# Experts' first product with the weight slices stationary instead of the tokens

**Profiler page.** The page is one execution under the profiler, slowest core; times in us unless marked ns, Lnnn a source line. Parts: engine busy times, 40 slices in busy tenths (PEclk is TensorE's granted clock), DMA queues, the critical chain, the costliest instruction groups (busy, mean ns, idle before and its releaser), DMA issues.

```text
span 839.1 us, 13702 instructions
## 1 busy us (share of the span) xinstructions
PE 791.8 (94%) x4674; PEld 677.9 (81%) x4675; DVE 518.0 (62%) x1093; ACT 416.0 (50%) x991; POOL 303.0 (36%) x235
## 2 busy tenths in 40 slices
PE   3789999999999999999999999939999999999995
PEld 3578888888888888888898899837888888888883
DVE  4856665567555765576557334366676767767752
ACT  5578876656765676567666554523113223123000
POOL 4358743324332433343323221624325053253100
PEclk9999999999999999999999999959999999999998
DMA  9851111112110211021101200419363635634110
GB/s 321 278 172 41 36 36 36 35 35 74 35 35 24 83 38 36 18 73 36 36 17 40 101 0 1 139 63 334 130 206 102 230 113 189 223 113 163 51 38 25
DMA packets 33460, 78.78 MB, mean 94 GB/s; under 512 B 3744, under 2 KB 4544, under 8 KB 33408
## 3 DMA queue, kind: packets, MB, share of 16 engines
q1 hardware_dynamic: 18064, 36.38, 13.6%
q10 hardware_dynamic: 12224, 31.46, 10.8%
q0 software_dynamic: 3120, 10.26, 3.1%
HBM read 65.71 MB, written 12.37 MB: 93 GB/s over the span
## 4 chain that ended last, share of the span: by engine, by line
PE 88%; ACT 4%; DVE 3%; issue 2%; DMA 1%; POOL 1%; SPq 0%; DVEq 0%; POOLq 0%; ACTq 0%
PE acc L403 23%; PE ps_h L388 23%; PE ps_h L513 14%; PE acc L532 14%; PE ps_s L354 3%; PE acc L521 2%; PE misc L372 2%; PE ps_s L365 2%; PE misc L421 2%; PE misc L502 1%; ACT ps_s L620 1%; PE misc L414 1%; ACT ps_h L620 1%; DMA mask_sb<-in_masks 1%; ACT u_sb L635 1%
## 5 line engine op out<-in xcount | busy, mean ns | idle before, releaser
L1045 POOL TENSOR_TENSOR g_lo<-u_sb,g_hi 128x384 fp32r<-128x384 f32 x96 | 97.0, 1010 | 293.9 <-DVE g_hi L784 293.7
L388 PE MATMUL ps_h<-xT_hi,w_hi 128*128 128x384 f32 x384 | 133.9, 349 | 1.3 <-DVE xT_lo L767 1.3
L388 PE MATMUL ps_h<-xT_lo,w_hi 128*128 128x384 f32 x384 | 130.2, 339 | 0.0
L388 PE MATMUL ps_h<-xT_hi,w_lo 128*128 128x384 f32 x384 | 130.1, 339 | 0.0
L631 ACT ACTIVATE u_sb<-u_sb 128x384 f32<-128x384 f32 x96 | 50.3, 524 | 155.4 <-DVE u_sb L773 155.4
L403 PE MATMUL acc<-w_hi,g_hi 128*128 128x512 f32 x288 | 119.7, 416 | 2.0 <-ACT rows L646 1.1
L403 PE MATMUL acc<-w_lo,g_hi 128*128 128x512 f32 x288 | 113.1, 393 | 0.0
L403 PE MATMUL acc<-w_hi,g_lo 128*128 128x512 f32 x288 | 112.8, 392 | 0.0
L773 DVE TENSOR_SCALAR u_sb<-ps_h 128x384 f32<-128x384 f32 x96 | 53.5, 557 | 93.3 <-PE ps_h L388 93.3
L1083 POOL TENSOR_TENSOR w_lo<-stage,w_hi 128x1024 f32 (+1 forms) x32 | 75.7, 2395 | 34.7 <-ACT w_hi L581 25.0
L581 ACT ACTIVATE w_hi<-stage 128x1024 f32 (+1 forms) x32 | 31.6, 1048 | 109.0 <-issue 91.1
(11 more groups left out here) (166 smaller groups left out, 1638.5 us busy)
## 6 DMA issues: line engine op xcount, KB each, us to landing
stage<-in_w ACTq DMA_DIRECT2D x32, 512.0 KB, 4.9
stage<-in_pack SPq DMA_DIRECT2D x44, 352.0 KB, 2.9
stage_w<-in_w ACTq DMA_DIRECT2D x28, 512.0 KB, 4.1
x_row<-dispatched_x SPq DMA_DIRECT2D x22, 258.0 KB
w_loaded<-in_w_in SPq DMA_DIRECT2D x8, 512.0 KB, 7.5
w_loaded<-in_w_out SPq DMA_DIRECT2D x8, 512.0 KB, 5.0
dispatched_x<-x2T SPq DMA_DIRECT2D x8, 258.0 KB, 5.4
stage_w<-in_w SPq DMA_DIRECT2D x4, 512.0 KB, 6.6
```

Source lines behind the costliest of these rows:

```text
L388: mm = pe.matmul(ps_h[f % 2][:, 0:CHUNK], w[:, o:o + P], x[:, c % 2, k, :], start=(k == 0 and w is w_hi and x is xT_hi), stop=(k == KD - 1 ...
L1045: nc.gpsimd.tensor_tensor(g_lo[:, n % RING, :], u_sb[:, n % RING, :], g_hi[:, n % RING, :].bitcast(F32), ALU.subtract).then_inc(g_lo_done, 1)
```

**Old kernel.**

| What | Value |
|---|---|
| Median of 3 timed runs (lowest, highest) | 842.98 us (841.63, 845.3) |
| Span of the profiled execution, first to last instruction | 839.1 us |
| TensorE matmuls busy | 791.8 us, 94% |
| TensorE weight loads busy (they overlap the matmuls) | 677.9 us, 81% |
| VectorE / ScalarE / GpSimd busy | 62% / 50% / 36% |
| TensorE's share of the chain that ended last | 88% |
| Granted TensorE clock, 580 to 820 us | 1.00 |

**Reference program.**

```python
logits = x @ w_gate                      # x: 2304 x 512
e_idx = np.argmax(logits, axis=1)
...
for e in range(E):                       # 8 experts
    mask = e_idx == e
    h = np.maximum(x[mask] @ w1[e], 0.0) # w1[e]: 512 x 1024
    ye = h @ w2[e]                       # w2[e]: 1024 x 512
    out[mask] = gate_w[mask, None] * eom[mask, e, None] * ye
```

**Patch.** The first product's operands change places. Before, a 128x128 slice of x was stationary and 512 columns of w1 moved, 24 matmuls a tile. Now a 128x128 slice of w1 is stationary and the 128 tokens of x move, 96 matmuls a tile, and the result comes out with the hidden index on the partitions, as the second product needs it. The 8 transposes of the hidden values go, and VectorE splits them from `he` in SBUF. `e1_done` counts halves, the relu of a half begins when that half is done, and TensorE waits for the relu of the tile before ahead of a first product.

```diff
@@ -504,22 +503,19 @@
 
             def first_product(t, parity):
                 pe.wait_ge(xe_hi_done, t + 1)
-                for half in range(2):
+                pe.wait_ge(relu_done, t + 1)
+                for f in range(FE // P):
+                    to = ps_h[f // 4][:, f % 4 * P:(f % 4 + 1) * P]
                     for x, w in ((xe_hi, w_hi), (xe_hi, w_lo), (xe_lo, w_hi)):
-                        if half == 0 and x is xe_lo:
+                        if f == 0 and x is xe_lo:
                             pe.wait_ge(xe_ready, t + 2)
                         for k in range(KD):
-                            o = parity * SET * PIECE + k * PIECE + half * 512
-                            mm = pe.matmul(ps_h[half][:, :], x[:, k * P:(k + 1) * P], w[:, o:o + 512],
+                            o = parity * SET * PIECE + k * PIECE + f * P
+                            mm = pe.matmul(to, w[:, o:o + P], x[:, k * P:(k + 1) * P],
                                            start=(k == 0 and x is xe_hi and w is w_hi),
                                            stop=(k == KD - 1 and x is xe_lo))
-                mm.then_inc(e1_done, 1)
-
-            def transpose_hidden(t):
-                pe.wait_ge(relu_done, t + 1)
-                for k in range(FE // P):
-                    mm = pe.transpose(acc[1 + k // 4][:, (k % 4) * P:(k % 4 + 1) * P], he[:, k * P:(k + 1) * P], ident[:, :])
-                mm.then_inc(th_done, 1)
+                    if f % 4 == 3:
+                        mm.then_inc(e1_done, 1)
 
             def second_product(t, e, parity):
                 pe.wait_ge(w2_lo, KD * e + KD)
@@ -538,14 +534,12 @@
                 first_product(t + 1, nxt)
                 transpose_x(t + 2)
                 second_product(t, e, own)
-                transpose_hidden(t + 1)
 
             pe.wait_ge(counts_read, 1)
             transpose_x(0)
             pe.wait_ge(w1_lo, KD)
             first_product(0, 0)
             transpose_x(1)
-            transpose_hidden(0)
             pe.wait_ge(table_ready, 1)
             def expert(e, own, last):
                 tiles = pe.value_load(table[0:1, bass.ds(e, 1)], min_val=1, max_val=N // P)
@@ -711,7 +705,7 @@
 
             def expert_weights(e, more):
                 base = act.value_load(table[0:1, bass.ds(e + NE - 1, 1)], min_val=1, max_val=N // P + NE)
-                act.wait_ge(e1_done, base)
+                act.wait_ge(e1_done, base + base)
                 w1_hi(e)
                 act.wait_ge(e2_done, base)
                 w2_hi(e)
@@ -961,18 +955,20 @@
                 nc.vector.tensor_tensor(xe_lo[:, :], misc[:, :], xe_hi[:, :].bitcast(F32), ALU.subtract).then_inc(xe_ready, 1)
 
             def relu(t):
-                dve.wait_ge(e1_done, t + 1)
+                dve.wait_ge(heT_ready, 2 * t + 2)
                 for half in range(2):
+                    dve.wait_ge(e1_done, 2 * t + half + 1)
                     ins = nc.vector.tensor_scalar(he[:, half * 512:(half + 1) * 512], ps_h[half][:, :], 0.0, None, ALU.max)
                 ins.then_inc(relu_done, 1)
 
             def hidden_tile(t):
-                dve.wait_ge(th_done, t + 1)
+
+                dve.wait_ge(relu_done, t + 2)
                 for half in range(2):
                     part = slice(half * 512, (half + 1) * 512)
-                    nc.vector.tensor_copy(heT_hi[:, part], acc[1 + half][:, :]).then_inc(heT_hi_done, 1)
+                    nc.vector.tensor_copy(heT_hi[:, part], he[:, part]).then_inc(heT_hi_done, 1)
                     dve.wait_ge(heT_hi_done, 2 * t + half + 1)
-                    nc.vector.tensor_tensor(heT_lo[:, part], acc[1 + half][:, :], heT_hi[:, part].bitcast(F32), ALU.subtract
+                    nc.vector.tensor_tensor(heT_lo[:, part], he[:, part], heT_hi[:, part].bitcast(F32), ALU.subtract
                                             ).then_inc(heT_ready, 1)
 
             def y_tile(t, last=False):
@@ -991,6 +987,7 @@
 
             nc.vector.sem_inc(y_ready, 1)
             nc.vector.sem_inc(heT_ready, 2)
+            nc.vector.sem_inc(relu_done, 1)
             nc.vector.sem_inc(y_free, 1)
             nc.vector.sem_inc(xe_ready, 1)
             split_w2(0, range(KD))
```

More of the change, by code:

```diff
@@ L219, in build @@
         relu_done = sem("relu_done")
-        th_done = sem("th_done")
         heT_ready = sem("heT_ready")
```

**Outcome.** The changed kernel took 952.41 us (median of 4 runs, 951.68 to 952.97), the kernel before 842.62 us (median of 4): a ratio of 1.13, 95% interval 1.1279 to 1.1321. It is 109.8 us slower; the forecast was 88 us slower, and 952.41 us lies 0.4 us above the top of its range.

What follows compares the result with a forecast made beforehand. TensorE, never at rest in the experts' stage, was taken to bound the kernel. Per tile 10.66 us added less 6.48 us removed gives 4.18 us, times 21 = 88 us, on 842.98 us: 931 us, range 910 to 952.

Steps and rivals of the forecast that it cites:

- load-bound spacing: First product: each of the 96 short matmuls is paced by its own 128-column load, 0.111 us each, 10.66 us in all.
- granted clock of 1.00: Experts' stage: TensorE taken as busy in all of 580 to 820 us at this clock, the other engines waiting for it.
- What the change removes: Per tile, from the first transpose of the hidden values to the end of the first product: 6.48 us removed.
- The strongest way to the other side: First product: float32r loads overlap, moving sets 0.063 us; 96 cost 6.05 us, kernel 834 us; chance 0.06 of over 0.5% faster.

**Why the prediction was wrong by 22 us, though its load-bound spacing came.**

- **The main cause, as forecast.** The change swaps 24 matmuls that move 512 columns for 96 that move 128, and each needs its own load of 128 float32r weight columns. That load sets the spacing: 0.112 us (four in 0.45 us), where the forecast had taken 0.111 us. A tile takes 16.71 us and not 12.50, 4.21 us more; the forecast said 4.18. For 21 tiles that is 88.5 us of the 109.8 us. With half of each load left out, and the count and the moving columns kept, the kernel took 833.27 us; with half of the moving left out and the loads whole the spacing at the full clock stayed 0.112 us (that kernel took 1098.47 us, as its clock kept falling to half). The Trainium skill, "TensorE: Matmul & The Clock Gate", section "LDWEIGHTS (loading the stationary operand)", puts a load at its columns divided by 1.2, in ns, which makes an estimate of 107 ns for 128; at the full clock this trace agrees within 5 ns (112 ns), at the half clock the spacing was 213 ns. The Trainium skill, the same page, section "Back-to-back issue gap", gives about 81 ns a matmul for 128 moving columns; at the full clock it was 112 ns here, and the measurement decides.
- **The step that failed: the clock.** The forecast took the granted clock of 1.00 that it read in the middle of the experts' stage for the whole of it, and counted its low start in neither kernel: the term stood at nothing in the sum, and the range was sized by the spacing alone. Before, the clock rose from 1.2 to 2.4 GHz after 3.3 us of wide matmuls. After, 43 us of load-bound narrow matmuls, with one idle time of 0.78 us, did not raise it; it rose at 610.2 us, 3.4 us into the first wide ones. The first two tiles' first products took 20.51 and 20.54 us (563.21 to 583.72, 585.58 to 606.12) where a later one took 10.67 us (914.90 to 925.57): 19.7 us more for the two. Idle 2.5 us ahead of the last tile's second product, the clock fell once more, and 3.4 us at half cost some 1.6 us. Together with the 88.5 us this makes 109.8 us, as measured. That it meets to the tenth is luck: smaller terms are left out on both sides, as the 1.9 us by which the first tile's second product was longer, at half to 610 us, and the 1.3 us that the low start cost the kernel before. Why wide matmuls raised the clock and these did not stays open.
- **That it was the clock was shown by raising it.** Twelve unused wide matmuls ahead of each of the first two first products kept the clock at full from 565 us to the idle time ahead of the last tile's second product, and the kernel took 933.48 us, 18.9 us less than the change alone and near the 931 us of the forecast.
- **What the change removes was sized right.** The forecast had 6.48 us a tile; 12.50 us less the 6.04 us that a tile now spends outside its first product is 6.46 us. The transposes in it took 0.79 us a tile. The rest of the change is worth less than that with a wide first product: with the transposes left out and the 24 wide matmuls put back the kernel took 831.34 us, 11.5 us below before and not 16.6: TensorE waited 7.3 us in all for hidden values that VectorE now casts from SBUF, and four of these casts were held up beside GpSimd's work. In the changed kernel no cast fell beside it, and this wait is 2.5 us in all, against 1.9 us in the kernel before.
- **The strongest way to the other side** was that the moving sets the pace at 0.063 us, a value for which the forecast gave no row, and 834 us. It failed on the load. With loads of 64 columns the spacing was 0.061 us and the time 833.27 us, so it was the right arithmetic for a load half as long.

**What to carry to other kernels.**

Which operand is stationary is a choice between few long and many short matmuls, and a short one costs what its load costs: with float32r and 128 stationary columns anything under some 245 moving columns pays for the load (an estimate from 0.112 us for the load and 0.233 us for 512 moving columns, in proportion). Read the spacing of starts of matmuls that move next to nothing before turning a product round. Then ask in what state of the clock the new stream begins: this load-bound stream did not raise it, and the low start cost as long as the stream lasted.

**What was not expected of the hardware.**

- At the half clock two tiles' load-bound first products ran for 43 us, with one idle time of 0.78 us, without the clock rising, while the same 96 matmuls with loads of 64 columns saw it rise about 3 us in. At the full clock the same load-bound stream held it for 26 us when its idle time was filled but for 0.2 us, and lost it 1.8 us after the second of two idle times, 0.92 and 1.35 us; with 64 moving columns it was lost 3 to 6 us into each first product from the third on, with no idle time. With loads of 64 columns idle times of 0.92, 2.02 and 2.51 us all left it at full, yet with the wide first product put back it fell about 1 us after the 2.51 us ahead of the last tile. No run here says what decides it.
- A float32 to float32r cast of 128x512 on VectorE took 0.43 us (median) from SBUF and 0.68 us from PSUM. From SBUF four of 42 took 2.10 to 2.61 us in the kernel with the wide first product put back, each beside a GpSimd subtraction of 2.4 us; from PSUM all 42 took 675 to 692 ns, though six of them ran beside one. The Trainium skill, "SBUF — State Buffer", section "SBUF: two separate sides", has VectorE and GpSimd share a port pair that goes to the one that starts first for its whole instruction, when the VectorE operation runs in a two-port mode. This trace agrees: the cast of 2.54 us began 0.09 us after a subtraction and ended 0.28 us after it.
